# Storing the low parts of split fp32 products as bf16, with both cross terms in bf16 and grouped behind the high products

**Profiler page.** One profiled execution on the slowest core, in us unless ns is written; L12 is line 12 of the kernel. 1 busy time (PEld: TensorE's weight loads), 2 busy tenths in 40 slices (PEclk: granted clock), 3 DMA queues, 4 the chain that ended last, 5 costly groups with the idle time before them and its releaser, 6 DMA issues.

```text
span 2370.5 us, 37152 instructions
## 1 busy us (share of the span) xinstructions
PE 2324.2 (98%) x15003; PEld 1916.1 (81%) x15003; DVE 1042.0 (44%) x2051; ACT 696.6 (29%) x1317; POOL 1265.8 (53%) x1193
## 2 busy tenths in 40 slices
PE   6899999999989999999999999999999999999999
PEld 4778888887778888888888888888888888888887
DVE  5977777774333343233333333333333432323232
ACT  4555555554311111111121111111211223222222
POOL 6777566662255554454555455554545575434432
PEclk9999999999999999999999999999999999999999
DMA  3134333332431221121132112112211310000001
GB/s 109 55 113 128 117 114 118 107 112 86 153 102 49 85 79 50 32 85 49 49 83 72 59 50 85 49 55 79 84 49 49 101 31 16 19 14 14 14 23 58
DMA packets 127930, 165.79 MB, mean 70 GB/s; under 512 B 6864, under 2 KB 72848, under 8 KB 127760
## 3 DMA queue, kind: packets, MB, share of 16 engines
q1 hardware_dynamic: 127760, 163.42, 22.8%
HBM read 126.07 MB, written 37.32 MB: 69 GB/s over the span
## 4 chain that ended last, share of the span: by engine, by line
PE 74%; DMA 1%; DVE 0%; ACT 0%; SPq 0%; issue 0%; ACTq 0%
PE bank L1450 41%; PE bank L1435 31%; PE bank L212 2%; DMA h_early<-h_out 1%; PE bank L1372 0%; PE bank L1457 0%; PE bank L1364 0%; DMA route_dram<-x_sum 0%; ACT h_out L222 0%; SPq L1242 0%; ACT L1511 0%; DVE route L1643 0%; DVE colsum L1638 0%; DVE route L1631 0%; DVE rowsum L1625 0%
## 5 line engine op out<-in xcount | busy, mean ns | idle before, releaser
L1325 POOL TENSOR_TENSOR h_hl<-h_out,h_hl 128x512 fp32r<-128x512 f32 x480 | 616.6, 1291 | 815.8 <-ACT h_hl L1531 815.8
L1450 PE MATMUL bank<-h_hl,w_hl 128*128 128x512 f32 x4320 | 993.8, 389 | 0.4 <-issue 0.4
L1450 PEld LDWEIGHTS bank<-h_hl,w_hl 128*128 128x128 f32 x4320 | 810.7, 188 | 169.1 <-issue 0.7
L1531 ACT CAST h_hl<-h_out 128x512 fp32r<-128x512 f32 x480 | 296.2, 620 | 1078.1 <-DVE h_out L1592 1059.4
L1435 PE MATMUL bank<-x_early,w_hl 128*128 128x512 f32 x1764 | 409.4, 390 | 6.3 <-ACT h_out L222 6.3
L1435 PEld LDWEIGHTS bank<-x_early,w_hl 128*128 128x128 f32 x1764 | 332.2, 188 | 75.8 <-issue 6.7
L1592 DVE SCALAR_TENSOR_TENSOR h_out<-bank,w_raw 128x512 f32<-128x512 f32 x260 | 179.9, 692 | 374.5 <-PE bank L1435 367.5
L1435 PE MATMUL bank<-x_late,w_hl 128*128 128x512 f32 x1440 | 332.9, 389 | 0.0
L1435 PEld LDWEIGHTS bank<-x_late,w_hl 128*128 128x128 f32 x1440 | 270.3, 188 | 56.1
L1613 DVE TENSOR_TENSOR x_sum<-x_sum,bank 128x512 f32<-128x512 f32 x216 | 146.9, 686 | 348.9 <-PE bank L1450 348.9
L212 PE MATMUL bank<-x_early,w_hl 128*128 128x512 f32 x1116 | 298.5, 406 | 0.0
(11 more groups left out here) (125 smaller groups left out, 1880.5 us busy)
## 6 DMA issues: line engine op xcount, KB each, us to landing
w_raw<-in_moe_w SPq DMA_DIRECT2D x50, 768.0 KB, 5.2
h_early<-h_out SPq DMA_DIRECT2D x124, 256.0 KB, 2.5
h_raw<-h_early SPq DMA_DIRECT2D x31, 1024.0 KB, 5.5
w_raw<-route_dram SPq DMA_DIRECT2D x96, 256.0 KB, 4.9
kq_t<-in_kq_rows SPq DMA_DIRECT2D x48, 256.0 KB, 2.8
kv<-in_kv_cols SPq DMA_DIRECT2D x24, 384.0 KB, 3.6
w_raw<-in_moe_w_in SPq DMA_DIRECT2D x4, 768.0 KB, 4.8
w_raw<-in_moe_w_out SPq DMA_DIRECT2D x4, 768.0 KB, 4.4
```

The costliest lines, as they stand in the source:

```text
L1325: pool.tensor_tensor(h_hl[:, s % 2, 1, f, :], gated[:, n % 2, :], h_hl[:, s % 2, 0, f, :].bitcast(F32), ALU.subtract).then_inc(pool_lo, 1)
L1450: m = pe.matmul(bank[:, 4 + kc, :], w2_hl[hn % 2][:, a, f, kc * P:(kc + 1) * P], h_hl[:, s % 2, c, f, :], start=n + f == 0, stop=n == len( ...
L1531: act.copy(h_hl[:, s % 2, 0, f, :], gated[:, n % 2, :]).then_inc(act_h, 1)
```

**Timings so far.**

| what | value |
| --- | --- |
| time, median of three runs | 2371.44 us |
| profiled execution: its span, beside the three times | 2370.5 us, beside 2370.43, 2371.44 and 2372.16 us |
| PE busy | 2324.2 us (98%), 15003 matmuls |
| PEld (weight loads) busy | 1916.1 us (81%) |
| GpSimd busy | 1265.8 us (53%) |
| VectorE busy | 1042.0 us (44%) |
| ScalarE busy | 696.6 us (29%) |
| chain that ended last | PE 74%: L1450 (`down`) 41%, L1435 (`up`) 31%, L212 (early) 2% |
| granted TensorE clock | 0.90 in the first 50 us, 0.97 from 650 to 780 us, else 0.99 to 1.00 |

**Reference program.**

```python
logits = x @ w_gate                      # x 3072 x 384, w_gate 384 x 8
for e in range(8):
    h = np.maximum(x @ w1[e], 0.0)       # w1[e] 384 x 1024
    out += P[:, e:e + 1] * (h @ w2[e])   # w2[e] 1024 x 384
h = out @ w_in                           # w_in 384 x 2048
y = (h * (1.0 / (1.0 + np.exp(-1.702 * h)))) @ w_out
```

**Change tried.** The low parts are stored as bf16. High by high stays fp32r. In the two cross terms both operands are bf16: the low part, and of the other operand's fp32r high part the upper 16 bits of each element, read in place with a stride of two 16-bit elements (`upper`). Inside each accumulation the order becomes all high by high products, then all high by low, then all low by high; before, the three stood together for each slice of the contraction. The two accumulations of the gate logits, already in this order, take the new kinds as well. Waits and signals stay where they are.

```diff
@@ masks and parts @@
-PARTS = ((0, 0), (0, 1), (1, 0))
+PARTS = 3
+def upper(t):
+    halves = t.bitcast(BF16)
+    return bass.AP(halves.tensor, halves.offset + 1, [*halves.ap[:-1], [2, halves.ap[-1][1] // 2]])
+
+def part(n, w_hi, w_lo, x_hi, x_lo):
+    return ((w_hi, x_hi), (upper(w_hi), x_lo), (w_lo, upper(x_hi)))[n]
...
-        w1_hl = [sb(f"w1_hl{n}", [P, 2, KC, FH], F32R) for n in range(2)]
-        x_early = sb("x_early", [P, 2, KC, EARLY_TOK], F32R)
+        w1_hi = [sb(f"w1_hi{n}", [P, KC, FH], F32R) for n in range(2)]
+        w1_lo = [sb(f"w1_lo{n}", [P, KC, FH], BF16) for n in range(2)]
+        x_early = sb("x_early", [P, KC, EARLY_TOK], F32R)
+        x_early_lo = sb("x_early_lo", [P, KC, EARLY_TOK], BF16)
...
@@ early_products @@
             for m in parts:
-                kc, (a, c) = m // len(PARTS), PARTS[m % len(PARTS)]
-                last = pe.matmul(bank[:, b, 0:TB], w1_hl[i % 2][:, a, kc, f * P:(f + 1) * P],
-                                 x_early[:, c, kc, blk * TB:(blk + 1) * TB], start=m == 0,
-                                 stop=m == KC * len(PARTS) - 1)
+                n_part, kc = m // KC, m % KC
+                at_f, at_t = slice(f * P, (f + 1) * P), slice(blk * TB, (blk + 1) * TB)
+                w, x_in = part(n_part, w1_hi[i % 2][:, kc, at_f], w1_lo[i % 2][:, kc, at_f],
+                               x_early[:, kc, at_t], x_early_lo[:, kc, at_t])
+                last = pe.matmul(bank[:, b, 0:TB], w, x_in, start=m == 0, stop=m == KC * PARTS - 1)
...
@@ early_w1_low; turned_low, gate_split, low and next_low alike @@
-            pool.tensor_tensor(w1_hl[i % 2][:, 1, kc, :], w1_raw[i % 2][:, kc, :],
-                               w1_hl[i % 2][:, 0, kc, :].bitcast(F32), ALU.subtract).then_inc(pool_w1e, 1)
+            pool.tensor_tensor(w1_lo[i % 2][:, kc, :], w1_raw[i % 2][:, kc, :],
+                               w1_hi[i % 2][:, kc, :].bitcast(F32), ALU.subtract).then_inc(pool_w1e, 1)
...
-        x_late = sb("x_late", [P, 2, KC, TOK - EARLY_TOK], F32R)
-        h_hl = sb("h_hl", [P, 2, 2, FC, TB], F32R)
-        w2_hl = [sb(f"w2_hl{n}", [P, 2, FC, DM], F32R) for n in range(2)]
+        x_late = sb("x_late", [P, KC, TOK - EARLY_TOK], F32R)
+        x_late_lo = sb("x_late_lo", [P, KC, TOK - EARLY_TOK], BF16)
+        h_hi = sb("h_hi", [P, 2, FC, TB], F32R)
+        h_lo = sb("h_lo", [P, 2, FC, TB], BF16)
+        w2_hi = [sb(f"w2_hi{n}", [P, FC, DM], F32R) for n in range(2)]
+        w2_lo = [sb(f"w2_lo{n}", [P, FC, DM], BF16) for n in range(2)]
...
@@ gated_low @@
-                        pool.tensor_tensor(h_hl[:, s % 2, 1, f, :], gated[:, n % 2, :],
-                                           h_hl[:, s % 2, 0, f, :].bitcast(F32), ALU.subtract).then_inc(pool_lo, 1)
+                        pool.tensor_tensor(h_lo[:, s % 2, f, :], gated[:, n % 2, :],
+                                           h_hi[:, s % 2, f, :].bitcast(F32), ALU.subtract).then_inc(pool_lo, 1)
...
@@ up @@
-                        for kc in range(KC):
-                            for n, (a, c) in enumerate(PARTS):
-                                m = pe.matmul(bank[:, f, :], w1_hl[hn % 2][:, a, kc, f * P:(f + 1) * P],
-                                              x_block(c, kc, b), start=n + kc == 0,
-                                              stop=n == len(PARTS) - 1 and kc == KC - 1)
+                        at_f = slice(f * P, (f + 1) * P)
+                        for n in range(PARTS):
+                            for kc in range(KC):
+                                w, x_in = part(n, w1_hi[hn % 2][:, kc, at_f], w1_lo[hn % 2][:, kc, at_f],
+                                               x_block(0, kc, b), x_block(1, kc, b))
+                                m = pe.matmul(bank[:, f, :], w, x_in, start=n + kc == 0,
+                                              stop=n == PARTS - 1 and kc == KC - 1)
...
@@ down @@
-                        for f in range(FC):
-                            for n, (a, c) in enumerate(PARTS):
-                                m = pe.matmul(bank[:, 4 + kc, :], w2_hl[hn % 2][:, a, f, kc * P:(kc + 1) * P],
-                                              h_hl[:, s % 2, c, f, :], start=n + f == 0,
-                                              stop=n == len(PARTS) - 1 and f == FC - 1)
+                        at_m = slice(kc * P, (kc + 1) * P)
+                        for n in range(PARTS):
+                            for f in range(FC):
+                                w, g_in = part(n, w2_hi[hn % 2][:, f, at_m], w2_lo[hn % 2][:, f, at_m],
+                                               h_hi[:, s % 2, f, :], h_lo[:, s % 2, f, :])
+                                m = pe.matmul(bank[:, 4 + kc, :], w, g_in, start=n + f == 0,
+                                              stop=n == PARTS - 1 and f == FC - 1)
```

More of the change, by code:

```diff
@@ L157, in build @@
         gate_raw = sb("gate_raw", [P, KC, E])
-        gate_hl = sb("gate_hl", [P, 2, KC, E], F32R)
+        gate_hi = sb("gate_hi", [P, KC, E], F32R)
+        gate_lo = sb("gate_lo", [P, KC, E], BF16)
         rowsum = sb("rowsum", [P, NT])
@@ L210, in early_products @@
             for m in parts:
-                kc, (a, c) = m // len(PARTS), PARTS[m % len(PARTS)]
-                last = pe.matmul(bank[:, b, 0:TB], w1_hl[i % 2][:, a, kc, f * P:(f + 1) * P],
-                                 x_early[:, c, kc, blk * TB:(blk + 1) * TB], start=m == 0,
-                                 stop=m == KC * len(PARTS) - 1)
-            if KC * len(PARTS) - 1 in parts:
+                n_part, kc = m // KC, m % KC
[3 more added lines that the diff above has]
+                last = pe.matmul(bank[:, b, 0:TB], w, x_in, start=m == 0, stop=m == KC * PARTS - 1)
+            if KC * PARTS - 1 in parts:
                 last.then_inc(pe_e, 1)
@@ L260, in early_w1_high @@
             wait(act, pe_e, PASS_FIRST[i - 1] if i > 0 else 0)
-            act.copy(w1_hl[i % 2][:, 0, kc, :], w1_raw[i % 2][:, kc, :]).then_inc(act_w1e, 1)
+            act.copy(w1_hi[i % 2][:, kc, :], w1_raw[i % 2][:, kc, :]).then_inc(act_w1e, 1)
         def early_w1_low(pool, i, kc):
             pool.wait_ge(act_w1e, KC * i + kc + 1)
-            pool.tensor_tensor(w1_hl[i % 2][:, 1, kc, :], w1_raw[i % 2][:, kc, :],
-                               w1_hl[i % 2][:, 0, kc, :].bitcast(F32), ALU.subtract).then_inc(pool_w1e, 1)
+            pool.tensor_tensor(w1_lo[i % 2][:, kc, :], w1_raw[i % 2][:, kc, :],
+                               w1_hi[i % 2][:, kc, :].bitcast(F32), ALU.subtract).then_inc(pool_w1e, 1)
         with ExitStack() as at:
@@ L306, in build @@
             BT, BE, BC = 0, 4, 6
-            PRODUCTS = KC * len(PARTS)
+            PRODUCTS = KC * PARTS
             LOW = 4096.0
@@ L536, in logit_products @@
                         pe.wait_ge(dve_gate, 2)
-                        for n, (a, c) in enumerate(PARTS):
+                        at_t = slice(b * TB, (b + 1) * TB)
+                        for n in range(PARTS):
                             for kc in range(KC):
-                                m = pe.matmul(bank[0:E, to, 0:TB], gate_hl[:, a, kc, :],
-                                              x_early[:, c, kc, b * TB:(b + 1) * TB], start=n + kc == 0,
-                                              stop=n == len(PARTS) - 1 and kc == KC - 1)
+                                w, x_in = part(n, gate_hi[:, kc, :], gate_lo[:, kc, :],
+                                               x_early[:, kc, at_t], x_early_lo[:, kc, at_t])
+                                m = pe.matmul(bank[0:E, to, 0:TB], w, x_in, start=n + kc == 0,
+                                              stop=n == PARTS - 1 and kc == KC - 1)
                         m.then_inc(pe_lt, 1)
@@ L698, in turned @@
                         act.wait_ge(pe_t, t + 1)
-                        act.copy(x_early[:, 0, :, t * P:(t + 1) * P],
+                        act.copy(x_early[:, :, t * P:(t + 1) * P],
                                  bank[:, b, 0:DM].rearrange("p (k t) -> p k t", k=KC)).then_inc(act_t, 1)
@@ L896, in turned_low @@
                         dve.wait_ge(act_t, t + 1)
-                        dve.tensor_tensor(x_early[:, 1, :, at], bank[:, b, 0:DM].rearrange("p (k t) -> p k t", k=KC),
-                                          x_early[:, 0, :, at].bitcast(F32), ALU.subtract).then_inc(dve_t, 1)
+                        dve.tensor_tensor(x_early_lo[:, :, at], bank[:, b, 0:DM].rearrange("p (k t) -> p k t", k=KC),
+                                          x_early[:, :, at].bitcast(F32), ALU.subtract).then_inc(dve_t, 1)
                     def logits_out(b, at):
@@ L907, in gate_split @@
                         dve.wait_ge(ld_gate, 16)
-                        dve.tensor_copy(gate_hl[:, 0, :, :], gate_raw[:, :, :]).then_inc(dve_gate, 1)
+                        dve.tensor_copy(gate_hi[:, :, :], gate_raw[:, :, :]).then_inc(dve_gate, 1)
                         dve.wait_ge(dve_gate, 1)
```

(33 more changed lines are left out.)

**Effect.** Faster: a run takes 0.59% less time than it did.

The change took the time from 2370.93 to 2356.78 us (medians of four runs each), a ratio of 0.9941 with a 95% interval of 0.9927 to 0.9955: 14 us, where 53 were forecast. The time lies inside the forecast range, but at its slow end.

A forecast was written before the change was run, and what follows sets the result against it. TensorE was taken to bound the kernel from about 650 us; 58 us off 5760 bf16 products, less half of about 6 us in early products and about 2 at routing, left 53 us: 2318 us, range 2298 to 2358 us.

The forecast's parts named there:

- TensorE sets the time from about 650 us on: From there to the end TensorE was taken as the bound, busy for all 500.00 us between 1000 and 1500 us.
- at most 13.3 ns a product to gain: Matmuls stood 226.6 ns apart and columns need 213.3 ns; removing the difference from 5760 bf16 products saves at most 77 us.
- take 10 ns of it away: Each of 5760 bf16 products was to lose 10 ns of its time above the columns, 58 us in all.
- the gap: The 13.3 ns of each TensorE matmul that are not columns, expected to belong mainly to fp32r and its long load.
- the way to a slower kernel: Unhidden fp32r load behind bf16, once in each of 840 accumulations at 188 ns: 158 us; chance of slower 0.09.
- the 2475: The end time in us forecast if fp32r loads behind bf16 products were not hidden, costing 158 us.
- counted with 3 us: About 6 of the 58 us lay in 855 early attention-stage products; half was counted because hand-overs between engines also wait.
- the new order is free: The new order inside an accumulation was to change no wait, since each waits once ahead of its first product.
- The narrower writes of the other engines: Narrower writes of GpSimd, VectorE and the gate were held off the path; GpSimd was busy 262 of 500 us.

**Why the prediction was wrong in size.**

The kernel became 14 us faster (ratio 0.9941, 0.9927 to 0.9955), and the forecast was 53 us. The main cause of the shortfall: of the two cross terms only the one with a packed moving operand got faster (215.8 ns a product for 226.6, while the other stayed at 226), and 23 of the 27 us that it gained in the late stage (from the first `up` product behind the routing to the end, 1708.0 us before and 1702.8 after) were lost again in changing between fp32r and bf16. Two thirds of what the kernel did gain came from the attention stage, 10.5 us of the 15.6 by which the two profiled executions differ.

- That TensorE sets the time from about 650 us on, with columns unchanged and at most 13.3 ns a product to gain, was right. Products stood 226.6 ns apart before; with every product bf16 and every moving operand packed they stood 215.8 ns apart, and the kernel took 2265.6 us. The Trainium skill, "TensorE: Matmul & The Clock Gate", section "Wait — 56ns, not 53.3ns?", gives 215.7 ns for this, and that run agrees.
- The step that failed is "take 10 ns of it away" from all 5760 bf16 products, because the gap was put down to fp32r and its long load. For bf16 products the gap hangs on how the moving operand is read. Low weights by the upper halves of the high part are bf16 too, but their moving operand is read 512 elements at a stride of two, and eight of them in a row, in a run that laid them side by side, took 1.81 us, 226 ns each, as fp32r does. With a packed operand in that term alone the kernel took 2330.8 us, and the late stage fell by another 22.7 us, 9.1 ns a product. In the late stage the length of the load had no part in it: it fell from 188 to 97 ns, while this term's distance stayed, and strided weights (99 ns) were as good as packed ones.
- Changing kinds was taken to cost nothing in the sum, and an fp32r load that no longer hides behind a bf16 product was named as the way to a slower kernel, at 188 ns for each of 840 accumulations (158 us on top of 2318 are 2476; the 2475 is a slip). Such a price exists, but it is smaller and lies elsewhere: about 19 ns for each change to bf16 and back and about 4 ns on each fp32r product, 23 us in the late stage. In `up` it took 30 of 33 ns of gain, in `down` 33 of 45. With the kinds alternating product by product the kernel took 2392.5 us, slower than before; with every second accumulation in the opposite order, half the changes, 2349.4 us. The fp32r load behind bf16, the one that was suspected, runs ahead as always. It is the first bf16 load behind fp32r that does not: it stands 0.27 us behind "issue" and starts with its own matmul, and that product takes 12 ns more than the packed ones behind it.
- In sum, for the late stage: 2508 packed bf16 products at 10.8 ns give 27 us, 2508 strided ones 1 us, the changes of kind take 23 us back, which leaves 5; 5.1 were measured.
- The attention stage was counted with 3 us and gave 10.5 (its end moved from 580.06 to 569.54 us; between two runs with the same code there it varied by 2.5 us). With all its early products fp32r the stage ended at 579.3 us and the kernel took 2367.5 us, so their type is the reason. 285 packed products at 10.8 ns are the 3 us. The rest was left out of the prediction: the early products run in 154 pieces between short, mostly 16-bit products, and a piece that begins with fp32r loses 89 ns on average at its first product. Before, all of them did; after, 79, and the 75 others make 6.7 us. Here the long fp32r load, wrongly given for the late stage, fits: 190 ns for 97, 93 more, with only short products ahead of it.
- That the time still lies inside the forecast range, 1.2 us from its slow end, is luck: with no more than the 3 us counted for the attention stage it would have been about 2364 us.
- That the new order is free was right as far as waits go: with the order alone, all products fp32r, the kernel took 2372.5 us, ratio 1.0002 (0.9992 to 1.0011). With bf16 the grouping is worth about 34 us: the late stage takes 1736.6 us with the kinds alternating, for 1702.8. The narrower writes of the other engines did not shorten the attention stage: with them in place and fp32r early products it ended at 579.3 us.

What stays open is the mechanism behind the 12 ns at the first bf16 product and the 4 to 9 ns on fp32r ones; the records show where they fall, not why, and whether another instruction between the kinds would hide the first load was not tried. Nor is it shown why fp32r itself stands 226.6 ns apart: its elements of four bytes, read as such, and the stride of four bytes of the upper halves cost the same, but no fp32r product had a short load. For the upper halves the stride was not parted from the start at an odd element.

**What to carry to other kernels.**

When a product is made narrower for speed, look at how its moving operand lies in memory: a view of every second bf16 element ran no faster than fp32r, while strided weights were free, so the in-place view belongs on the weights' side. A packed copy on the moving side would be worth up to the 26 us between 2356.8 and 2330.8 us here; the run that shows them used the low parts in its place, so what writing the copy costs was not measured. Keep the kinds in long runs, and turn the order of every second accumulation so that runs of fp32r meet (6.3 us here, at no cost in work). Short 16-bit products are poor neighbours of fp32r ones: a piece of early products that began with fp32r behind them lost 89 ns on average, and one that began with bf16 lost nothing. To begin such pieces with the bf16 kinds throughout would be the next thing to try; it was not.

**What the runs showed of the hardware.**

- Products of 512 columns at a granted clock of 1.00 stood 226.6 ns apart as fp32r, 226 ns as bf16 with a moving operand at a stride of two elements, and 215.8 ns as bf16 with a packed one. The Trainium skill, "SBUF — State Buffer", section "Door 1: The DMA port swizzle (why `[64,N]` ≈ `[32,N]`)", says that accesses which fall into the same line of 16 bytes run at full bandwidth, two or more of them being needed. By that rule this stride, with four elements in a line, would be free; here it cost about 10 ns a product, and the measurement decides.
- Weight loads of 128x128 took 188 ns as fp32r and 96 to 100 ns as bf16, packed or strided. "TensorE: Matmul & The Clock Gate" of the Trainium skill, section "Weight-path perf modes — Fast Weight Load (FWL) and DoubleRow", names the fast load's read pattern as packed or strided, and the rows have the same time for both patterns; whether these loads are the fast ones no run shows.
- A weight load in bf16 behind fp32r products started with its own matmul, 0.27 us after the load ahead of it had ended, in every order of the kinds that was run; the load in fp32r behind bf16 products ran ahead. The first packed bf16 product behind fp32r took 227 to 228 ns to the next start, for 215.8 of the packed ones behind it.
- Fp32r products in accumulations that also hold bf16 took 231 to 236 ns to the next start, for 226.6 among fp32r alone.
- Behind short, mostly 16-bit products (48 to 256 columns) an fp32r product of 512 columns took 316 ns to the next start (mean of 154), a packed bf16 one 216 and a strided one 227; their loads took 190 and 97 ns.
